# Moving the two maxima of phi from GpSimd to ScalarE, with a new order of the engines' programs

**Trace summary.** The page is one execution under the profiler, slowest core; times in us unless marked ns, Lnnn a source line. Parts: engine busy times, 40 slices in busy tenths (PEclk is TensorE's granted clock), DMA queues, the critical chain, the costliest instruction groups (busy, mean ns, idle before and its releaser), DMA issues.

```text
span 1058.8 us, 15807 instructions
## 1 busy us (share of the span) xinstructions
PE 1031.7 (97%) x5792; PEld 924.2 (87%) x5792; DVE 656.0 (62%) x1322; ACT 300.4 (28%) x737; POOL 244.9 (23%) x268
## 2 busy tenths in 40 slices
PE   6998899999999999999999999999999999999998
PEld 3776666668999999999999999999999999999997
DVE  4887778788865454454544577756556565565654
ACT  4887668776321121121211334001010010100100
POOL 8999999995000000000000000000000000000000
PEclk8999899999999999999999999999999999999999
DMA  4543344321420000000000033000000000000000
GB/s 153 162 156 106 128 132 133 114 76 42 141 100 1 1 1 0 0 0 0 0 0 0 0 119 101 18 1 31 0 30 0 0 30 0 30 0 0 30 0 30
DMA packets 22008, 49.35 MB, mean 47 GB/s; under 512 B 5184, under 2 KB 5328, under 8 KB 21968
## 3 DMA queue, kind: packets, MB, share of 16 engines
q1 hardware_dynamic: 21968, 48.85, 13.9%
HBM read 44.04 MB, written 4.79 MB: 46 GB/s over the span
## 4 chain that ended last, share of the span: by engine, by line
PE 83%; POOL 11%; DVE 3%; issue 1%; ACT 1%; DMA 1%; POOLq 0%; SPq 0%; DVEq 0%
PE ps L587 38%; PE ps L600 19%; PE ps L608 19%; POOL phi_exp L405 2%; PE ps L473 2%; POOL phi L412 2%; POOL phi_z L378 1%; POOL phi L418 1%; PE ps L552 1%; POOL v_split L362 1%; PE ps L512 1%; POOL phi L398 1%; DVE x_all L1015 1%; POOL x_all L370 1%; POOL w L341 1%
## 5 line engine op out<-in xcount | busy, mean ns | idle before, releaser
L587 PE MATMUL ps<-x_hi,w 128*128 128x384 f32 x1536 | 391.2, 335 | 0.0
L587 PEld LDWEIGHTS ps<-x_hi,w 128*128 128x128 f32 x1536 | 279.3, 188 | 7.3
L587 PE MATMUL ps<-x_lo,w 128*128 128x384 f32 x768 | 257.7, 335 | 0.0
L600 PE MATMUL ps<-h_hi,w 128*128 128x384 f32 x768 | 194.9, 334 | 0.0
L608 PE MATMUL ps<-w,h_hi 128*128 128x512 f32 x576 | 179.0, 391 | 0.0
L587 PEld LDWEIGHTS ps<-x_lo,w 128*128 128x128 f32 x768 | 144.1, 188 | 0.0
L600 PEld LDWEIGHTS ps<-h_hi,w 128*128 128x128 f32 x768 | 138.4, 188 | 0.3 <-DVE h_lo L1059 0.2
L1057 DVE CAST h_hi<-act_tmp 128x384 fp32r<-128x384 f32 x192 | 69.1, 360 | 101.2 <-PE ps L600 54.5
L600 PE MATMUL ps<-h_lo,w 128*128 128x384 f32 x384 | 128.3, 334 | 0.0
L808 ACT ACTIVATE e_act<-ps 128x384 f32<-128x384 f32 x96 | 47.2, 492 | 283.2 <-PE ps L587 283.1
L608 PEld LDWEIGHTS ps<-w,h_hi 128*128 128x128 f32 x576 | 106.9, 188 | 18.3
(11 more groups left out here) (119 smaller groups left out, 1234.8 us busy)
## 6 DMA issues: line engine op xcount, KB each, us to landing
nat<-nat_in SPq DMA_DIRECT2D x16, 768.0 KB, 4.4
qk<-qk_t SPq DMA_DIRECT2D x16, 608.0 KB, 5.2
stage<-w_in SPq DMA_DIRECT2D x32, 256.0 KB, 2.7
stage<-w_out SPq DMA_DIRECT2D x32, 256.0 KB, 2.9
out<-rows_out SPq DMA_DIRECT2D x18, 256.0 KB, 2.0
r_rows<-r_dram SPq DMA_DIRECT2D x32, 128.0 KB, 2.7
r_rows<-r_dram SPq DMA_DIRECT2D x32, 16.0 KB, 2.7
r_dram<-r_turned SPq DMA_DIRECT2D x16, 4.5 KB
```

The lines of the kernel that those rows point to most:

```text
L587: mm = pe.matmul(ps[:, bank:bank + CHUNK], w[:, n, wp, 0, cols], xp[:, m, :], start=(m == 0 and part == 0), stop=(m == KM - 1 and part == 2))
L600: mm = pe.matmul(ps[:, Y_AT + 512 * m:Y_AT + 512 * m + CHUNK], w[:, n, wp, 1, cols], hp[:, n % 2, :], start=(n == 0 and part == 0), stop=( ...
```

**Old kernel.**

| what | value |
|---|---|
| median of 3 runs | 1060.11 us (1060.09 to 1060.68) |
| the profiled execution | 1060.6 us, its span 1058.8 us |
| PE busy | 1031.7 us (97%) |
| DVE busy | 656.0 us (62%) |
| ACT busy | 300.4 us (28%) |
| POOL busy | 244.9 us (23%) |

**Task.**

```python
# q, k, v: (4, 8, 576, 64); M_prev: (4, 8, 64, 64); z_prev: (4, 8, 64); x below: (2304, 512)
scores = where(causal, -1e9, q @ k.T / sqrt(64)); a = exp(scores - max); a /= sum + 1e-9
local = a @ v
phi(x) = where(x > 0, x, exp(x) - 1) + 1
mem_out = (phi(q) @ M_prev) / (phi(q) . z_prev + 1e-6)
g = 1 / (1 + exp(-beta)); x = g * mem_out + (1 - g) * local       # -> (2304, 512)
h = x @ w_in1; x = where(h > 0, h, exp(min(h, 0)) - 1) @ w_out1   # d_ff 2048
h = x @ w_in2; out = (h * clip(h + 3, 0, 6) / 6) @ w_out2
```

**Modification.** phi becomes max(q,0) + exp(-max(-q,0)). Both maxima are now Relu activations on ScalarE (`positive_q`, and `negative_q` with scale -1), and the exponential takes scale -1; GpSimd's `cut_q` and `phi_line` are gone. The order of the work in a group is new on all engines: GpSimd sums phi of a pair earlier and stores rows one group earlier, the rests of the three early weight tiles are made in halves (`lo_weights` with an index of the half, `hi_half` on ScalarE), TensorE's group begins with the chunk G of a pair and ends with its last products, and ScalarE and VectorE follow it. The transfers keep their order, and the early weight loads are issued one group later. The diff, cut where it renames semaphores or drops code before and after the loops that the new loops contain:

```diff
--- before.py
+++ after.py
...
@@ -300,8 +300,8 @@
             for g in range(3, PAIRS + 4):
                 if is_pair(g - 4):
                     spread_r(g - 4)
-                if g in (9, 11, 13):
-                    load_weights(STAGES + (g - 9) // 2)
+                if g in (10, 12, 14):
+                    load_weights(STAGES + (g - 10) // 2)
                 if is_pair(g - 1):
                     load_qk(g - 1)
                     load_nat(g - 1)
@@ -335,10 +335,12 @@
             pool.affine_select(out=ident[:, :], in_=ident[:, :], compare_op=ALU.not_equal, fill=1.0,
                                base=0, pattern=[[-1, P]], channel_multiplier=1).then_inc(masks_step, 1)
 
-            def lo_weights(n):
+            def lo_weights(n, x):
 
                 pool.wait_ge(w_hi_done, n + 1)
-                pool.tensor_tensor(w[:, n, 1], stage[:, n], w.bitcast(F32)[:, n, 0], ALU.subtract).then_inc(w_split, 1)
+                lo = pool.tensor_tensor(w[:, n, 1, x], stage[:, n, x], w.bitcast(F32)[:, n, 0, x], ALU.subtract)
+                if x == 1:
+                    lo.then_inc(w_split, 1)
 
             def scale_q(p):
                 u = p % 2
@@ -397,20 +399,6 @@
                 ph = phi[:, u].rearrange("p t (a d) -> p (t a) d", a=2)
                 pool.tensor_tensor(ph, ph, f_nat[:, u, :].rearrange("p (x o) -> p x o", o=1).to_broadcast([P, 2 * QT, D]), ALU.mult).then_inc(phi_scaled, 1)
 
-
-            def cut_q(p):
-                u = p % 2
-                pool.wait_ge(nat_loaded[u], 16 * (p // 2 + 1))
-                q = nat[:, u, QT * P:2 * QT * P].rearrange("p (t c) -> p t c", t=QT)
-                pool.tensor_scalar(phi_exp[:, :, :], q, 0.0, 1.0, ALU.min, ALU.mult).then_inc(q_cut, 1)
-
-            def phi_line(p):
-                u = p % 2
-                if p >= 2:
-                    pool.wait_ge(turned[TAIL], p - 1)
-                q = nat[:, u, QT * P:2 * QT * P].rearrange("p (t c) -> p t c", t=QT)
-                pool.tensor_scalar(phi[:, u], q, 0.0, 1.0, ALU.max, ALU.mult).then_inc(phi_line_done, 1)
-
             def phi_sum(p):
                 u = p % 2
                 pool.wait_ge(phi_line_done, p + 1)
@@ -419,33 +407,28 @@
 
             scale_q(0)
             pool.memset(prob[:, :, P_ALL - D:P_ALL], 0.0).then_inc(zeros_ready, 1)
-            for g in range(2, PAIRS + 2):
-                if is_pair(g - 3):
-                    phi_by_z(g - 3)
-                    round_vm(g - 3)
-                if is_pair(g - 2) and g >= 3:
-                    scale_q(g - 2)
-                if is_pair(g - 2):
-                    cut_q(g - 2)
-                    phi_line(g - 2)
-                if is_pair(g - 3):
-                    factors(g - 3)
-                    low_vm(g - 3)
-                if is_pair(g - 5):
-                    store_x(g - 5)
+            for g in range(1, PAIRS + 2):
+                if is_pair(g - 1) and g >= 2:
+                    scale_q(g - 1)
+                if is_pair(g - 2):
+                    phi_sum(g - 2)
                 if is_pair(g - 3):
                     scale_phi(g - 3)
-                if g in (7, 9, 11):
-                    lo_weights((g - 7) // 2)
-                if is_pair(g - 2):
-                    phi_sum(g - 2)
-
-            phi_by_z(PAIRS - 1)
-            round_vm(PAIRS - 1)
-            low_vm(PAIRS - 1)
-            factors(PAIRS - 1)
+                if is_pair(g - 4):
+                    store_x(g - 4)
+                if g in (8, 10, 12):
+                    lo_weights((g - 8) // 2, 0)
+                if g in (9, 11, 13):
+                    lo_weights((g - 9) // 2, 1)
+                if is_pair(g - 2):
+                    phi_by_z(g - 2)
+                if is_pair(g - 1):
+                    round_vm(g - 1)
+                if is_pair(g - 2):
+                    low_vm(g - 2)
+                    factors(g - 2)
+
             scale_phi(PAIRS - 1)
-            store_x(PAIRS - 3)
             store_x(PAIRS - 2)
             store_x(PAIRS - 1)
 
...
                 if is_pair(g - 2):
                     turn(g - 2, G)
                 if is_pair(g - 3):
                     times_m(g - 3)
+                    first_rows(g - 3)
+                if is_pair(g - 2):
+                    turn(g - 2, C00)
                 if is_pair(g - 1):
                     scores(g - 1, 4)
-                if is_pair(g - 3):
-                    first_rows(g - 3)
-                if is_pair(g - 2):
-                    turn(g - 2, C00)
-                if is_pair(g - 1):
                     scores(g - 1, 3)
                 if is_pair(g - 2):
                     turn(g - 2, C01)
@@ -650,19 +615,23 @@
                     first_values(g - 2, 0)
                     turn(g - 2, R)
                     first_values(g - 2, 1)
+                    turn(g - 2, C11)
+                    turn(g - 2, C2)
+                if is_pair(g - 1):
+                    scores(g - 1, 1)
+                if is_pair(g - 2):
+                    turn(g - 2, C3)
+                    times_v(g - 2, 1)
+                    turn(g - 2, PHI)
+                if is_pair(g - 1):
+                    scores(g - 1, 0)
+                if is_pair(g - 2):
+                    times_v(g - 2, 2)
+                    turn(g - 2, TAIL)
+                    times_v(g - 2, 4)
+                    times_v(g - 2, 3)
 
...
@@ -714,6 +683,14 @@
                 if n >= KF:
                     act.wait_ge(hidden_used, KF * (CHUNKS - 1) + (n - KF) + 1 + 2)
                 act.activation(w[:, n % KF, 0], stage[:, n % STAGES], ACT.Copy).then_inc(w_hi_done, 1)
+
+            def hi_half(n, x):
+
+                if x == 0:
+                    act.wait_ge(w_loaded[n], 32)
+                hi = act.activation(w[:, n, 0, x], stage[:, n, x], ACT.Copy)
+                if x == 1:
+                    hi.then_inc(w_hi_done, 1)
 
             def exp_last(p):
                 u, at = p % 2, last_at(QT * p)
@@ -771,9 +748,25 @@
                     cp = act.activation(phi_t_hi[:, EDGE:S], ps[:, at:at + REST], ACT.Copy)
                 cp.then_inc(rounded[c], 1)
 
+
+            def negative_q(p):
+                u = p % 2
+                act.wait_ge(nat_loaded[u], 16 * (p // 2 + 1))
+                if p >= 1:
+                    act.wait_ge(phi_done, p)
+                q = nat[:, u, QT * P:2 * QT * P].rearrange("p (t c) -> p t c", t=QT)
+                act.activation(phi_exp[:, :, :], q, ACT.Relu, scale=-1.0).then_inc(q_negated, 1)
+
+            def positive_q(p):
+                u = p % 2
+                if p >= 2:
+                    act.wait_ge(turned[TAIL], p - 1)
+                q = nat[:, u, QT * P:2 * QT * P].rearrange("p (t c) -> p t c", t=QT)
+                act.activation(phi[:, u], q, ACT.Relu).then_inc(phi_line_done, 1)
+
             def exp_q(p):
-                act.wait_ge(q_cut, p + 1)
-                act.activation(phi_exp[:, :, :], phi_exp[:, :, :], ACT.Exp).then_inc(phi_exp_done, 1)
+                act.wait_ge(q_negated, p + 1)
+                act.activation(phi_exp[:, :, :], phi_exp[:, :, :], ACT.Exp, scale=-1.0).then_inc(phi_exp_done, 1)
 
             def x_round(c, phase):
 
@@ -819,10 +812,25 @@
                 act.wait_ge(beta_loaded, 16)
                 act.activation(beta_exp[:, :], beta_sb[:, :], ACT.Exp, scale=-1.0).then_inc(gate_exp, 1)
 
-            exp_last(0)
-            gate_exponents()
-            exp_q(0)
-            for g in range(2, PAIRS + 1):
+            for g in range(1, PAIRS + 2):
+                if is_pair(g - 3):
+                    exp_rows(g - 3, 0, 1)
+                    round_chunk(g - 3, G)
+                if is_pair(g - 4):
+                    low_rows(g - 4)
+                    low_first(g - 4)
+                if is_pair(g - 2):
+                    positive_q(g - 2)
+                if is_pair(g - 3):
+                    round_chunk(g - 3, C00)
+                if is_pair(g - 2):
+                    exp_q(g - 2)
+                    exp_last(g - 2)
+                if g == 2:
+                    gate_exponents()
+                if is_pair(g - 3):
+                    round_chunk(g - 3, C01)
+                    round_chunk(g - 3, C10)
                 if is_pair(g - 2):
                     exp_rows(g - 2, 3, 0)
                 if is_pair(g - 3):
@@ -838,43 +846,21 @@
                     round_chunk(g - 3, C3)
                 if is_pair(g - 2):
                     exp_rows(g - 2, 2, 1)
+                if is_pair(g - 1):
+                    negative_q(g - 1)
+                if is_pair(g - 3):
+                    round_chunk(g - 3, PHI)
+                if is_pair(g - 2):
                     exp_rows(g - 2, 1, 0)
                 if is_pair(g - 3):
-                    round_chunk(g - 3, PHI)
                     round_chunk(g - 3, TAIL)
                 if is_pair(g - 2):
+                    exp_rows(g - 2, 0, 0)
                     exp_rows(g - 2, 1, 1)
```

(77 more changed lines are left out.)

**Outcome.** Run time went down by 1.4%.

The changed kernel takes 1045.5 us (median; 1045.05 to 1046.2), against 1060.37 us for the kernel before in the same comparison: a ratio of 0.986, interval 0.9843 to 0.9877, 14.9 us less. The profiled execution has a span of 1044.0 us against 1058.8 us.

What follows compares the result with a forecast made beforehand. It took GpSimd to bind the attention stage: 16 x (14.86 - 13.4) = 23 us, plus 7 us for weight rests, less some 7 us, gave about 23 us. It predicted 1037 us, range 1027 to 1049 us.

Steps and rivals of the forecast that it cites:

- The bound: Attention stage: GpSimd binds at 14.86 us a pair, 17.21 us with a weight rest, and stops binding at about 10.2 us.
- The new work on ScalarE: Two passes of 0.73 us each a pair in the attention stage, bringing ScalarE from 11.5 to about 13.0 us a pair.
- The prediction's rival: ScalarE, feeding two PSUM banks and doing the passes, binds at over 15 us a pair: 1068 us; chance of slower 0.05.
- The mis-sized term: The attention stage's total gain, about 23 us, from shorter pairs and hidden weight rests less an allowance.
- 7 us for the weight rests: Three weight rests on GpSimd, 2.36 us each, would fit in its slack, adding 7 us to the gain.
- the allowance: Some 7 us taken off the gain for the first pair, the last pair and ScalarE's half weight tiles.
- The period: Attention stage, per pair: falls from 14.86 to near 13.4 us, TensorE's 14.0 us less about 0.6 us; 16 pairs give 23 us.

**Why the prediction was right, and the term that was mis-sized.**

**The main cause.** The kernel became 14.9 us faster (1060.4 to 1045.5 us) because two passes of 2.32 us a pair left GpSimd, which had been the binding engine of the attention stage: it was busy 79.2 of 80 us there and is busy 56.3 us now. With those passes gone and placed nowhere, the rest of the kernel in its old order, it took 1038.9 us, 22.3 us under its own kernel before. So the relief is worth more than the change obtained: the change keeps two thirds of it. The two kernels are about 7 us apart, each taken against its own kernel before. The passes themselves need 1.9 us of that: with them on ScalarE in the old order, in a wait, the kernel took 1040.8 us. Even of these, 1.3 us lie in the first two gaps of the profiled executions, where the granted clock from 15 to 25 us was 0.50 with the passes and 0.75 without. The rest, about 5 us (4.7 between the medians, 5.2 between the spans), lies between that kernel and the changed one, which differ in the order of the engines' work.

**The bound was read rightly.** The prediction said that GpSimd binds, at 14.86 us a pair and 17.21 us with a weight rest, and that it would cease to. In the trace before, GpSimd starts its minimum over q every 14.86 us, or every 17.2 us with a weight rest, in all twelve periods from 43.1 to 228.5 us. The printed chain alone would not have shown that: from 122 us on it runs mostly through TensorE, ScalarE and VectorE. TensorE's granted clock fell in that kernel too, to 0.83 and 0.86 over 120 to 140 and 140 to 160 us, but GpSimd's period stayed what it was, so the clock did not set the time there. In the changed kernel GpSimd waits 51.2 us for TensorE.

**The new work on ScalarE was rightly taken as no bound, but how it is placed decides.** The prediction expected ScalarE at about 13.0 us a pair, below the new period; it was busy 72.7 of 80 us, 12.5 us a pair. Leaving both Relus out of the changed kernel gave 1046.0 us, no gain, so there they are free. In the old order, straight ahead of the exponentials that TensorE waits for, the same passes cost 1.09 us a pair (steady period 14.60 us with them, 13.51 us without) and the kernel took 1055.2 us. One place earlier, in a wait of 1.20 us for TensorE, they cost 0.02 us a pair, and the kernel took 1040.8 us. So the place of two cheap passes alone is worth 14.4 us. The prediction's rival was ScalarE as a binding engine at over 15 us a pair, as it must feed the two banks of turned chunks and do the passes. It came out only in part, and not in the changed kernel: at the worst place that was tried ScalarE did hold TensorE up, but it was busy 67.8 of 80 us, TensorE waited for the exponential of the last row tile and not for a rounded chunk, and the period was 14.60 us.

**The mis-sized term is the gain, put at 23 us, which came out as 14.8 us (of spans).** The prediction added 16 pairs at 14.86 less 13.4 us and 7 us for the weight rests, and took 7 us off for the ends of the stage and the half weight tiles. The first two were too large by 5.1 and 6.6 us, the allowance by 3 us, which by luck made up for part of it:

- The period. It was put at 13.4 us, TensorE's busy 14.0 us less 0.6 us. The steady one is 13.72 us, which takes 16 x 0.32 = 5.1 us off the sum. TensorE alone accounts for 13.5 us: in the old order with relieved GpSimd it is busy 159.9 of the 160 us from 60 us on with the passes left out and 159.4 us with them in ScalarE's wait, at 13.51 and 13.53 us a pair. So the estimate for TensorE's own work was good to 0.1 us, and what was missed is 0.2 us of waiting. The new order brings that in: without the Relus the steady period is 13.72 us in it and 13.51 us in the old one. In the new order a loop of 13.7 us runs from TensorE over ScalarE's exponentials and copies and VectorE's sums, its maximum over the last row tile and the rest of chunk C00 back to TensorE, which waits there in each pair (timeline of the changed kernel, TensorE; idle time before in brackets). In the old order the maximum stands ahead of that rest too, but TensorE does not wait for it:

```profile
165.69 0.55 PE L495 MATMUL ps<-ident,prob 128*128 128x128 f32 x3 [0.21 <-DVE pt_lo L968]
```

- The early pairs. The prediction applied 14.86 us to all 16 pairs of the kernel before. Its GpSimd has less to do at first: it scales finished rows from 50.6 us on, and until then its period was 9.5, 13.49 and 13.47 us. The 15 gaps between VectorE's maxima over the last row tile come to 223.4 us, which is 15 x 14.86 = 222.9 us and 0.5 us more, though three weight rests of 2.36 us are among them. So the 7 us that the prediction added for those rests were used up by these pairs.
- The allowance. The changed kernel's first two gaps were 15.63 and 14.54 us, 2.7 us over the steady ones, and the six half weight tiles on ScalarE added 6 x 0.47 = 2.8 us. From these 5.5 us go about 1.6 us, since the start and the end of the stage gave 2.7 us where the sum counts 1.1 us for the 16th pair: 4 us in all, where 7 us were allowed.

In the first two gaps TensorE was idle 4.68 us for VectorE ahead of its instruction at 20.21 us. Its granted clock had fallen before that wait, which began at 15.5 us: it was 1.00 to 14 us, then 0.50, the lower level of 1.2 GHz, from 15 to 25 us, and 1.00 again from 26 us. TensorE had been busy 0.9 of the 2 us from 12 to 14 us, and was busy without a gap from 21 us until it rose. Four 64x512 score products took 2.02 us at 23.23 us and 1.13 us at 37.41 us. The Trainium skill, TensorE: Matmul & The Clock Gate, section "What's actually happening", names 1.2 GHz as the level after idling and 2.4 GHz as that of sustained work; the two granted levels agree, though here the fall came ahead of the long wait. The clock is not what sets the new order apart: in the old order with the passes in ScalarE's wait it was 0.50 over the same 10 us, but TensorE was busy 8.2 us of them, and here 5.3 us.

**What the new order costs.** The changed kernel took 1045.5 us, and the old order with the passes in ScalarE's wait 1040.8 us. Spans differ by 5.2 us. By the gaps in the two traces, some 2.0 us of it lie in the first two gaps, 1.2 us in the weight tiles (six of +0.47 us against three of +0.53 us) and 2.5 us in the steady 0.19 us, less 0.4 us at the end. This division is read from traces. With the Relus left out of both, the new order took 1046.0 us and the old one 1038.9 us, so the order as a whole is what costs. No run took it apart, so which of its parts is to blame for which piece is only argued, except for the half weight tiles: with them rounded on GpSimd those groups took 13.7 us and 14.4 to 15.1 us in turn, and the kernel 1045.4 us, so nothing was gained in sum.

**What stays open.** In the new order the printed chain ran through a Relu in 10 of the 11 gaps from 60 us on, and taking the Relus away moved nothing: ScalarE waited longer for VectorE's maxima in their place (14.3 us in sum instead of 5.9 us), and the chain entered ScalarE behind them, at the last turned chunk of phi. Two paths of nearly equal length meet there. What would shorten both was not tried. Nor do the runs price the new order with the maxima on GpSimd fairly: that kernel took about 1.04 times the time before, as GpSimd and TensorE then worked in turn at 20.6 us a pair (in the profiled execution), but another placing of the two passes might have avoided it.

**What to carry to other kernels.**

When a full engine is relieved, the gain is its period less the floor of the next engine, pair by pair; take that floor from a stretch where the next engine runs without a gap, and count the stages in which the full engine wasn't yet full. Then place the moved work in a wait of the engine that receives it: the same 1.25 us cost 0.02 us a pair inside a wait of 1.20 us and 1.09 us a pair ahead of what TensorE waited for. Before writing a new order of all engines, try the old one with the moved work in its largest wait; here it was 4.7 us faster than the new one (1040.8 against 1045.5 us).

**What the runs showed of the hardware that was not expected.**

- A maximum or minimum on GpSimd was dear. Over 128x640 f32, its tensor_scalar with a minimum or maximum (and a multiplication by 1) took 2358 ns, its tensor_scalar with two multiplications 730 ns, and a two-input addition 1562 ns. ScalarE's Relu over the same tile took 736 to 745 ns. By the Trainium skill, GPSIMD Engine Reference, section "4.1 Engine selection", a one-input operation on GpSimd is roughly at line rate; the multiplication agrees and the maximum does not, and here the measurement decides.
- Relu beside Exp and Copy cost no further table load: the changed kernel's trace has a single one, 1.28 us at the start, as before. The Trainium skill, ScalarE: Activation LUTs, section "Table sets: the hidden batching unit", says that relu is in every set, and the trace agrees.
- A pass can stand on the printed chain of waits and yet cost nothing: with the two Relus left out the kernel took 1046.0 us, with them 1045.5 us. Only leaving them out showed that.
- TensorE's granted clock can fall by half without costing time where another engine binds: it was 0.50 from 124 to 130 us in the kernel before, and GpSimd's period in that stretch was 14.86 or 17.2 us as elsewhere.
